# Low parts of the weights of the first phase: made by TensorE in PSUM and read out by ScalarE

## The edit

In the first phase TensorE makes the low part of each of the 27 pieces: for each half of 384 columns it multiplies the identity by the raw piece and adds minus the identity times the high part, in PSUM tiles that are free in that phase, and ScalarE copies the result to the low half of w_split. TensorE's four matmuls and ScalarE's copy of a piece stand in the slot after that of its high part. The 21 pieces of the second phase stay with GpSimd. w_raw gets a fourth buffer and w_split a third, and at the start of each phase with MLP work TensorE waits until all 27 low parts are made.

```diff
-RW = 3
+RW = 4
+WS = 3
...
+        def rest(j):
+
+            return (ops if j % 2 else hps)[:, 0:2, 0:DM]
...
@@ gpsimd @@
+            pool.affine_select(out=minus[:], in_=minus[:], compare_op=ALU.not_equal, fill=-1.0,
+                               base=0, pattern=[[-1, P]], channel_multiplier=1).then_inc(consts, 1)
...
-                    if piece_at(moe, j) is not None:
+                    if moe and piece_at(moe, j) is not None:
                         split_low(piece_at(moe, j))
...
@@ scalar @@
+                    if not moe and j and piece_at(moe, j - 1) is not None:
+                        split_low(piece_at(moe, j - 1))
                     if piece_at(moe, j) is not None:
                         split_high(piece_at(moe, j))
+                if not moe and piece_at(moe, SL - 1) is not None:
+                    split_low(piece_at(moe, SL - 1))
...
-                if j >= 2:
-                    act.wait_ge(w_st[j % 2], j // 2 * 16)
-                act.activation(w_split[:, j % 2, :, 0], w_raw[:, j % RW], ACT.Copy).then_inc(w_hi, 1)
+                if j >= WS:
+                    act.wait_ge(w_st[j % WS], j // WS * 16)
+                act.activation(w_split[:, j % WS, :, 0], w_raw[:, j % RW], ACT.Copy).then_inc(w_hi, 1)
+
+            def split_low(j):
+
+                act.wait_ge(w_sub, j + 1)
+                act.activation(w_split[:, j % WS, :, 1], rest(j), ACT.Copy).then_inc(w_lo, 1)
...
@@ tensor @@
+            def subtract(j):
+
+                pe.wait_ge(w_hi, j + 1)
+                if j >= 2:
+                    pe.wait_ge(w_lo, j - 1)
+                for half_ in range(2):
+                    pe.matmul(rest(j)[:, half_], ident[:], w_raw[:, j % RW, half_], start=True, stop=False)
+                    mm = pe.matmul(rest(j)[:, half_], minus[:], w_split[:, j % WS, half_, 0].bitcast(F32),
+                                   start=False, stop=True)
+                mm.then_inc(w_sub, 1)
...
                     pe.wait_ge(y_evd, (G + 1) * CT)
+                    pe.wait_ge(w_lo, len(EARLY_AT))
                 for j in range(SL):
+                    if not moe and j and piece_at(moe, j - 1) is not None:
+                        subtract(piece_at(moe, j - 1))
...
+                if not moe and piece_at(moe, SL - 1) is not None:
+                    subtract(piece_at(moe, SL - 1))
```

More of the change, by code:

```diff
@@ L78, in program @@
         w_raw = sb("w_raw", [P, RW, 2, DM])
-        w_split = sb("w_split", [P, 2, 2, 2, DM], F32R)
+        w_split = sb("w_split", [P, WS, 2, 2, DM], F32R)
         wa = sb("wa", [P, RA, 2, KT_, P], F32R)
@@ L94, in program @@
         ident = sb("ident", [P, P])
+        minus = sb("minus", [P, P])
         Q = sb("Q", [P, 2, 2, WIDTH])
@@ L129, in program @@
         w_lo = sem("w_lo")
-        w_st = [sem("w_st0"), sem("w_st1")]
+        w_sub = sem("w_sub")
+        w_st = [sem(f"w_st{i}") for i in range(WS)]
         in_ld = [sem("in_ld0"), sem("in_ld1")]
@@ L243, in store_split @@
                 sp.wait_ge(w_lo, j + 1)
-                sp.dma_start(split[j], w_split[:, j % 2].rearrange("p a b d -> p (a b d)").bitcast(F32)).then_inc(w_st[j % 2], 16)
+                sp.dma_start(split[j], w_split[:, j % WS].rearrange("p a b d -> p (a b d)").bitcast(F32)).then_inc(w_st[j % WS], 16)
             def store_piece(j):
@@ L255, in load_a @@
                 if isinstance(G, int) and G == 0:
-                    sp.wait_ge(w_st[j % 2], (j // 2 + 1) * 16)
+                    sp.wait_ge(w_st[j % WS], (j // WS + 1) * 16)
                 sp.dma_start(wa[:, j % RA].rearrange("p a k f -> p (a k f)").bitcast(F32), split[j, :, 0:2 * DM])\
@@ L332, in _ @@
             pool.memset(masks[:], 1.0).then_inc(consts, 1)
-            pool.wait_ge(consts, 2)
+            pool.memset(minus[:], 0.0).then_inc(consts, 1)
+            pool.wait_ge(consts, 3)
+            pool.affine_select(out=minus[:], in_=minus[:], compare_op=ALU.not_equal, fill=-1.0,
+                               base=0, pattern=[[-1, P]], channel_multiplier=1).then_inc(consts, 1)
             pool.affine_select(out=ident[:], in_=ident[:], compare_op=ALU.not_equal, fill=1.0,
@@ L341, in _ @@
                                    pattern=[[-2 * m, 64 // m], [0, m]], channel_multiplier=1).then_inc(consts, 1)
-                pool.wait_ge(consts, 4 + 2 * l)
+                pool.wait_ge(consts, 6 + 2 * l)
                 pool.affine_select(out=v, in_=v, compare_op=ALU.is_ge, fill=0.0, base=m - 1,
@@ L382, in split_low @@
                 pool.wait_ge(w_hi, j + 1)
-                pool.tensor_tensor(w_split[:, j % 2, :, 1], w_raw[:, j % RW],
-                                   w_split[:, j % 2, :, 0].bitcast(F32), ALU.subtract).then_inc(w_lo, 1)
+                pool.tensor_tensor(w_split[:, j % WS, :, 1], w_raw[:, j % RW],
+                                   w_split[:, j % WS, :, 0].bitcast(F32), ALU.subtract).then_inc(w_lo, 1)
             def phase(att, moe):
@@ L540, in _ @@
             dve.wait_ge(zeroed, 1)
-            dve.wait_ge(consts, 17)
+            dve.wait_ge(consts, 19)
             def norm(b, c, step):
@@ L804, in _ @@
             pe.sem_inc(tr_done, 3)
-            pe.wait_ge(consts, 17)
+            pe.wait_ge(consts, 19)
             pe.wait_ge(zeroed, 1)
```

## What the kernel has to compute

```python
mag = np.sqrt(a_re * a_re + a_im * a_im)
scale = np.minimum(mag, 0.999) / (mag + 1e-06)
...
for t in range(S):
    new_re = ar * S_re - ai * S_im
    new_im = ar * S_im + ai * S_re
    S_re, S_im = (new_re + kv, new_im)
    y[:, :, t] = np.einsum('bhd,bhde->bhe', q[:, :, t], S_re)
...
for e in range(E):                        # x: (3072, 384), w1: (4, 384, 1024), w2: (4, 1024, 384)
    h = np.maximum(x @ w1[e], 0.0)
    out += p[:, e:e + 1] * (h @ w2[e])
...
h = x @ w_in                              # w_in: (384, 2048), w_out: (2048, 384)
g = np.maximum(0.01 * h, h)
return (g @ w_out).astype(np.float32)
```

## The kernel as it stood

| | before |
|---|---|
| time, median of three runs | 1795.56 us |
| time of the profiled execution | 1795.08 us |
| span of that execution | 1793.4 us |
| PE, DVE, ACT, POOL busy | 88%, 76%, 40%, 15% of the span |
| first matmul of an MLP (end of the first phase) | 216.5 us from the start |
| DVE busy from 20 to 60 us, 60 to 100, 100 to 150, 150 to 200 | 36.0 of 40, 35.4 of 40, 44.9 of 50, 45.9 of 50 us |
| PE busy in the same stretches | 8.0, 15.2, 18.2, 16.9 us |
| granted clock of PE from 190 to 210 us | 0.50 |
| GpSimd subtractions of w_split, all 48 | 93.6 us, 1954 ns each |

### Its profile

How to read it: one execution, slowest core, us unless ns; L and a number is a source line. 1 busy time by engine, 2 the same in 40 slices (tenths; PEclk the granted TensorE clock), 3 DMA queues, 4 the chain that set the end, 5 groups by cost and what they waited for, 6 DMA issues and landing times. The chain is left out here.

```text
span 1793.4 us, 49258 instructions
## 1 busy us (share of the span) xinstructions
PE 1585.9 (88%) x20400; PEld 1511.4 (84%) x20400; DVE 1365.9 (76%) x2495; ACT 709.4 (40%) x1450; POOL 266.6 (15%) x287
## 2 busy tenths in 40 slices
PE   0334589889999999999999999999999999999999
PEld 0323488879998999999898999999898999999999
DVE  7889987878877977977977977977977977842221
ACT  1343354353443444343344344444344444332232
POOL 3443332222101101101110110110110110100000
PEclk9997599999999999999999999999999999999999
DMA  3666599887775876677675786676775776668866
GB/s 71 203 210 209 168 354 338 260 289 258 225 203 168 239 229 209 188 224 209 207 235 158 223 245 197 197 217 201 215 226 181 208 233 191 194 193 245 254 213 214
DMA packets 154717, 390.19 MB, mean 218 GB/s; under 512 B 17024, under 2 KB 47744, under 8 KB 152192
## 3 DMA queue, kind: packets, MB, share of 16 engines
q1 hardware_dynamic: 154496, 387.04, 70.8%
HBM read 344.51 MB, written 42.47 MB: 216 GB/s over the span
## 5 line engine op out<-in xcount | busy, mean ns | idle before, releaser
L931 PE MATMUL ops<-wb,hid 128*128 128x384 f32 x3456 | 672.5, 341 | 11.4 <-DVE acc L744 6.7
L931 PEld LDWEIGHTS ops<-wb,hid 128*128 128x128 f32 x3456 | 597.1, 189 | 24.5 <-issue 14.7
L917 PE MATMUL hps<-xt,wa 128*128 128x384 f32 x2304 | 448.7, 338 | 7.3 <-DMA wa<-split 4.4
L917 PEld LDWEIGHTS hps<-xt,wa 128*128 128x128 f32 x2304 | 405.4, 190 | 10.3 <-DMA wa<-split 4.8
L793 DVE TENSOR_TENSOR hid<-act_t,hid 128x384 fp32r<-128x384 f32 x384 | 216.7, 564 | 238.3 <-ACT act_t L505 165.4
L821 PEld LDWEIGHTS sc<-qx,K 64*64 64x64 f32 x10752 | 190.9, 146 | 172.1 <-issue 164.1
L821 PE MATMUL sc<-qx,K 64*64 64x64 f32 x10752 | 214.2, 233 | 130.3 <-DVE A L664 53.8
L505 ACT ACTIVATE hid<-hps 128x384 fp32r<-128x384 f32 x256 | 125.6, 491 | 463.2 <-PE hps L917 463.1
L917 PE MATMUL hps<-x2t,wa 128*128 128x384 f32 x1152 | 218.6, 336 | 12.0 <-issue 12.0
L917 PEld LDWEIGHTS hps<-x2t,wa 128*128 128x128 f32 x1152 | 200.4, 188 | 14.7 <-issue 14.3
L664 DVE COPY_PREDICATED A<-masks,sc 128x512 f32<-128x512 int32 x168 | 149.4, 889 | 59.7 <-PE sc L821 59.7
(11 more groups left out here) (81 smaller groups left out, 1325.9 us busy)
## 6 DMA issues: line engine op xcount, KB each, us to landing
wa<-split SPq DMA_DIRECT2D x384, 384.0 KB, 3.9
wb<-split SPq DMA_DIRECT2D x384, 384.0 KB, 3.8
split<-w_split SPq DMA_DIRECT2D x48, 768.0 KB, 5.4
ins<-heads_in SPq DMA_DIRECT2D x48, 384.0 KB, 8.0
w_raw<-w SPq DMA_DIRECT2D x64, 192.0 KB, 5.1
vd<-values SPq DMA_DIRECT2D x24, 192.0 KB, 4.4
out<-acc SPq DMA_DIRECT2D x8, 576.0 KB, 3.4
w_raw<-w_in SPq DMA_DIRECT2D x16, 192.0 KB, 5.9
```

Of the source, the lines that this page charges most:

```text
L917: mm = pe.matmul(hps[:, j % 2, 0:TB], w[:, a, k], x[:, c, k], start=(k + a + c == 0), stop=(k == KT_ - 1 and a == 1))
L931: mm = pe.matmul(ops[:, t, 0:DM], hid[:, j % RH, a, t * C:(t + 1) * C], wb[:, j % RB, c], start=first and a + c == 0, stop=last and a == 1)
```

## Measured

Change in run time: +3.9%.

The kernel takes 1862.89 us, the median of four runs (1857.9 to 1866.82), against 1794.48 us before (also the median of four): 68 us more, a ratio of 1.0386 with a 95% interval of 1.0355 to 1.0416. The profiled execution has a span of 1855.9 us; with 1857.9 us it is the shortest of the four.

The account below looks back on a forecast made before the run. The prediction took VectorE to set the pace of the first phase. Its gain of 20 us, less 8 us at the hand-over and 6 us in the slots, gave -6 us: 1790 us, with a range of 1774 to 1805 us.

Parts of the forecast that it names:

- VectorE is slowed by GpSimd's subtraction, and without it the phase gets 20 us shorter: First phase, VectorE's products L636 and L648: without the 27 GpSimd subtractions they lose 11.3 and 9.3 us, about 20 us less.
- Four matmuls take 1.4 us, or 2.9 us at the lower clock: TensorE's subtraction of one piece: priced from nine matmuls of 384 columns in 3.25 us; 2.9 us at 1.2 GHz.
- The subtractions and copies in the slots of the first phase cost 2 us a chunk, 6 in all: First-phase slots: 27 subtractions and 27 copies, in order between score matmuls and copies VectorE waits for, add 6 us.
- At the hand-over, from the attention of the first phase to the first MLP, TensorE starts 7 to 10 us later: Start of the MLPs: TensorE waits for the last two subtractions and two more copies of 0.83 us each; 8 us taken.
- The strongest way to a slower kernel: at the lower clock TensorE paces the crowded slots, about 1804 us: First-phase slots: 2.9 us of subtraction beside scores, VectorE's gain lost in waits; slower by over 0.2% was given 0.30.

## Review

### Why the prediction was wrong

It forecast 1790 us, a little faster; the kernel took 1863 us. The main cause is that TensorE's subtraction was put in front of the score matmuls, on the chain that VectorE waits for, and that it costs there twice: by its own 4.3 us a piece, and by waiting before it for the high copy, ScalarE's copy of the piece to the high half of w_split. VectorE waited 87.5 us for scores in the first phase, against 3.5 before. With three of the four matmuls of a piece left out the kernel took 1825.6 us, with the subtraction moved behind the scores of its slot 1818.1 us, with both 1787.4 us, and without TensorE's part 1775.5 us. The loss adds up: in the first phase VectorE had 25 us less work and idled 80 us more, and TensorE began the MLPs 11 us after it instead of at once, which puts the first MLP matmul 66 us later.

*VectorE is slowed by GpSimd's subtraction, and without it the phase gets 20 us shorter.* The mechanism was right, and the size nearly. Two of VectorE's multiplications of 128x512 went from 1.20 and 1.11 us to 0.68 us, and its work in the first phase from 184.8 to 159.7 us. Not all of that is time: against the kernel with only the new buffers, 1788.1 us, the one in which neither GpSimd nor TensorE made the low parts took 1775.5 us and ended its first phase 17.7 us sooner. The Trainium skill says in "SBUF — State Buffer", section "Who interferes with whom", that a VectorE instruction with two inputs in SBUF and a GpSimd instruction that reads SBUF share one read interface, and that the later one blocks until the first is done. The trace of the kernel before agrees: a VectorE product that began during a subtraction took 1.79 us and ended 0.55 us after it.

*Four matmuls take 1.4 us, or 2.9 us at the lower clock.* Wrong by a factor of about two. The row that the price was taken from is one of nine matmuls of fp32r operands; the new ones have fp32 operands, and the trace holds two records for each. Four of them took 2.85 us in a stretch at the full clock (granted 1.00) and 5.5 us at the lower (granted 0.50), while nine fp32r matmuls of the same 384 columns took 1.83 us at the hand-over after the change, at a granted clock of 1.00. The nine of before, 3.25 us, had run at 0.50, so the price taken for the full clock was already one of the lower. The Trainium skill, "FP8 and Floating Point Precision", section "TensorE Precision Notes", says that true fp32 takes four passes through the array. The trace agrees in direction: 0.71 us a matmul against 0.20.

*The subtractions and copies in the slots of the first phase cost 2 us a chunk, 6 in all.* This is the step that failed. It was an estimate of a tax on idle engines, and no chain was followed. Nine of a chunk's sixteen slots have a subtraction, and six of its seven groups of score matmuls (five in the first chunk) came directly after one. TensorE's idle time there was not free to use. Before the change it idled 84.5 us in front of the scores, most of it until VectorE's merge of the group before had freed their place, 45 to 216.4 us (columns: busy us, mean ns | idle before):

```profile
L821 PE MATMUL sc<-qx,K 64*64 64x64 f32 x1299 | 40.5, 314 | 84.5 <-DVE A L664 53.8 <-ACT K L438 12.2 <-issue 9.8
```

The moment that the scores could run TensorE was to begin them. The in-order list now put a wait for ScalarE in front of them, 61 us in all, and ScalarE's list had a wait for TensorE in front of the next high copy, 64 us in all. The 6 us were some 84 us of added waits of VectorE for scores.

*At the hand-over, from the attention of the first phase to the first MLP, TensorE starts 7 to 10 us later.* Nearly right, 11 us, but partly by luck. The terms named, two subtractions of 1.4 to 2.9 us and two copies of 0.83 us, add up to 4.5 to 7.5 us only. The subtractions took 4.5 and 2.9 us, and four copies stood in the chain, since the high copy of the last piece too came after the low copy of the one before.

*The strongest way to a slower kernel: at the lower clock TensorE paces the crowded slots, about 1804 us.* It named length and not order, and the 1804 us were not worked out from its 2.9 us a piece, which were 5.5 at that clock. TensorE did not pace the phase by its work alone: it was busy for 144 of 262 us there. With the matmuls cut to a quarter, 59 us of VectorE's waits for scores stayed.

### What to carry to other kernels

An engine that idles is not a free engine when its idle time is a wait in a chain: work given to it in order stands in front of the next link, and everything that this work waits for becomes a link too. Before moving work there, write down for each slot what the engine waits for, what waits for it, and place the new work behind the link that is urgent, with inputs that are ready long before; here the place alone was worth 45 us. Take the price of a matmul from a row with the same operand type and at the same clock, and keep the parts of a change that pay by themselves: the two buffers gave 6.5 us without the rest.

### What the runs showed of the hardware

An fp32 matmul of 384 columns is two records in the trace and takes about 0.7 us at the full clock (four in 2.85 us, granted 1.00), more than three times the 0.20 us of an fp32r one (nine in 1.83 us, granted 1.00).

With less work on TensorE its matmuls ran slower. With a quarter of the subtraction matmuls the granted clock of the first phase was 0.68 instead of 0.83, and a record of the same 128x384 matmul took 0.79 us instead of 0.64. The scores, too, ran faster in the first phase of the changed kernel than before, 228 ns a record against 314; TensorE was busy there for 144 of 262 us instead of 69 of 206. In the kernel with the changed buffers and copies but without TensorE's subtractions they took 314 ns again, with TensorE busy for 68 of 184 us.

The granted clock of a stretch in which TensorE mostly idles has to be held against durations. Before the change it reads 1.00 from 60 to 150 us, yet a group of 64 score matmuls took 1.99 us there, as long as at 198 us where it reads 0.50, and 1.16 us at 284.57 us of the changed kernel, where it reads 1.00. So before the change the scores of that stretch ran as at the lower of the two clocks, 1.2 of 2.4 GHz, whatever the reading.
